# Dividing attention weights by their row sums before they are turned, in a sparse-attention and mixture-of-experts kernel

### What does this kernel compute?

```python
# attention, for 2 batches x 8 heads x 768 tokens x 64 features
scores = where(|i - j| < 16, q @ k.T / 8, -1e9)  ++  (q @ max_over_blocks_of_32(k).T / 8 + log(32))
a = exp(scores - max(scores));  a = a / (sum(a) + 1e-9)
x = a @ (v ++ mean_over_blocks_of_32(v))               # 1536 x 512
# gated feed-forward layer, then a mixture of 8 experts, one for each token
x = (silu(x @ w_gate) * (x @ w_val)) @ w_out
out = gate_w * sigmoid(x @ w_output_gate) * (relu(x @ w1[e]) @ w2[e])
```

### What does the change do?

The exponentials now also accumulate each row's sum (`accum_out`). `invert` on VectorE makes the reciprocals; the weights themselves are multiplied by them before they are turned, on GpSimd for even units (`scale_weights`) and on VectorE for odd ones. In `values` the values are now the stationary operand and the turned weights the moving one, so the product comes with features on partitions; the turns of x go, and ScalarE copies x out by units instead of by tiles. `normalise`, `turn_x` and the tile `x` are gone, and the engines' lists are ordered anew. The core of the diff:

```diff
 # tensor
             def turn_weights(n):
-                pe.wait_ge(exp_done, n + 1)
+                pe.wait_ge(p_scaled[g], t + 1)
             def values(n):
-                need(pe, norm_done, n)
+                need(pe, x_out, n)
                 for h in range(HG):
+                    rows_, at = slice(h % 2 * D, (h % 2 + 1) * D), (PG * g + h // 2) * P
                     for a in range(A):
-                        qs = slice(a * HALF, (a + 1) * HALF)
-                        mm = pe.matmul(ps[qs, PV_B, h * VD:(h + 1) * VD], pT[:, g, h, qs],
-                                       vw[0:SC, A * (t % TPB) + a, HG * g + h, :], start=True, stop=True)
+                        mm = pe.matmul(ps[rows_, PV_B, at + a * HALF:at + (a + 1) * HALF],
+                                       vw[0:SC, A * (t % TPB) + a, HG * g + h, 0:D],
+                                       pT[:, g, h, a * HALF:(a + 1) * HALF], start=True, stop=True)
-            def turn_x(t):
-                pe.wait_ge(norm_done, G * (t + 1))
-                turn(("x", t), x_flat, KT)
 # scalar
+            def copy_x(n):
+                t, g = n // G, n % G
+                act.wait_ge(pv_done, n + 1)
                 need(act, x_split, t)
-                act.activation(xraw[:, :, :], turned(("x", t)), ACT.Copy).then_inc(turn_emptied, 1)
+                act.activation(xraw[:, PG * g:PG * (g + 1), :],
+                               ps[:, PV_B, PG * g * P:PG * (g + 1) * P].rearrange("p (t n) -> p t n", n=P), ACT.Copy)\
+                   .then_inc(x_out, 1)
             def exponentials(n):
                 act.wait_ge(max_ready, n + 1)
+                need(act, rden_done, n - 1)
                 for h in range(HG):
-                    ins = act.activation(sc[:, g, h, :], sc[:, g, h, :], ACT.Exp, bias=nmax[:, g, h:h + 1])
+                    ins = act.activation(sc[:, g, h, :], sc[:, g, h, :], ACT.Exp, bias=nmax[:, g, h:h + 1],
+                                         accum_out=den[:, g, h:h + 1])
             for t in range(TPB - 1):
                 exponentials(G * t + 1)
+                if t > 0:
+                    copy_x(G * t - 1)
                 copy_q(t + 2)
                 exponentials(G * t + 2)
                 copy_weights(G * t + 1)
-                if t > 0:
-                    copy_x(t - 1)
+                copy_x(G * t)
 # vector
-            def normalise(n):
...
+            def invert(n):
+                g = n % G
+                dve.wait_ge(exp_done, n + 1)
+                dve.tensor_scalar(den[:, g, :], den[:, g, :], 1e-9, None, ALU.add).then_inc(den_done, 1)
+                dve.wait_ge(den_done, n + 1)
+                need(dve, p_scaled[g], n // G)
+                dve.reciprocal(rden[:, g, :], den[:, g, :]).then_inc(rden_done, 1)
+                if g == 1:
+                    dve.wait_ge(rden_done, n + 1)
+                    dve.tensor_tensor(sc[:, g, :, :], sc[:, g, :, :], rden[:, g, :].unsqueeze(2).to_broadcast([P, HG, SC]),
+                                      ALU.mult).then_inc(p_scaled[g], 1)
             masked(0)
             masked(1)
+            invert(0)
             for t in range(TPB - 1):
+                invert(G * t + 1)
                 copy_weights(G * t)
-                if t > 0:
-                    normalise(G * t - 1)
                 masked(G * t + 2)
                 masked(G * t + 3)
-                normalise(G * t)
+                invert(G * t + 2)
...
             for n in range(UPB, UNITS):
...
-                if n > UPB:
-                    normalise(n - 1)
+                if n < UNITS - 1:
+                    invert(n + 1)
 # gpsimd
+            def scale_weights(n):
+                pool.wait_ge(rden_done, n + 1)
+                pool.tensor_tensor(sc[:, n % G, :, :], sc[:, n % G, :, :],
+                                   rden[:, n % G, :].unsqueeze(2).to_broadcast([P, HG, SC]), ALU.mult)\
+                    .then_inc(p_scaled[n % G], 1)
+            scale_weights(0)
             place_sums(0, 0, TPB)
...
+            for t in range(TPB):
+                if t > 0:
+                    split_x(t - 1)
+                if t + 1 < TPB:
+                    scale_weights(G * (t + 1))
...
+            for t in range(TPB, NT - 1):
+                low_w(t - TPB + 4)
+                if t > TPB:
+                    split_x(t - 1)
+                scale_weights(G * (t + 1))
```

More of the change, by code:

```diff
@@ L112, in sparse_attention_moe @@
     TURN_ORDER = [("k", i) for i in range(TPB)] + [("q", 0), ("sum", 0), ("q", 1), ("q", 2), ("q", 3)]
[L113 to L122, removed]
+    TURN_ORDER += [("q", t) for t in range(4, TPB + 1)] + [("k", TPB + i) for i in range(TPB)] + [("sum", 1)]
+    TURN_ORDER += [("q", t) for t in range(TPB + 1, NT)]
     TURN = {what: i for i, what in enumerate(TURN_ORDER)}
-    assert len(TURN) == len(TURN_ORDER) == 4 * TPB + 2 + 2 * TPB
+    assert len(TURN) == len(TURN_ORDER) == 4 * TPB + 2
     x2_rows = nc.dram_tensor("x2_rows", [N, DM], F32, kind="Internal").ap()
@@ L219, in sparse_attention_moe @@
         ident = own("ident", [P, P])
-        x = own("x", [P, H, D])
         xraw = own("xraw", [P, KT, P])
         nmax = own("nmax", [P, G, HG])
-        den = own("den", [P, HG])
-        rden = own("rden", [P, HG])
+        den = own("den", [P, G, HG])
+        rden = own("rden", [P, G, HG])
         wr = own("wr", [P, KT, 2 * E])
@@ L304, in sparse_attention_moe @@
         rden_done = sem("rden_done")
-        norm_done = sem("norm_done")
+        p_scaled = [sem(f"p_scaled{g}") for g in range(G)]
+        x_out = sem("x_out")
         x_high = sem("x_high")
@@ L629, in _ @@
                                base=0, pattern=[[1, E], [-1, E]], channel_multiplier=0).then_inc(r_built, 1)
+            def scale_weights(n):
[3 more added lines that the diff above has]
+                    .then_inc(p_scaled[n % G], 1)
             def split_x(t):
                 b, at = t // TPB, tokens(t)
-                pool.wait_ge(turn_emptied, TURN["x", t] + 1)
+                pool.wait_ge(x_out, G * (t + 1))
                 pool.tensor_copy(xTh[b][:, :, at], xraw[:, :, :]).then_inc(x_high, 1)
@@ L657, in place_sums @@
                                      vsum[:, :, :].unsqueeze(1).to_broadcast([NBLK, A, H, VD])).then_inc(sums_out, 1)
+            scale_weights(0)
             place_sums(0, 0, TPB)
[L660 to L666, removed]
+            for t in range(TPB):
[3 more added lines that the diff above has]
+                    scale_weights(G * (t + 1))
+                if t in (TPB - 3, TPB - 2):
+                    low_w(t - (TPB - 3))
+            split_x(TPB - 1)
             low_w(2)
@@ L669, in _ @@
             low_w(3)
+            scale_weights(UPB)
             place_sums(1, 2, TPB)
[L671 to L675, removed]
+            for t in range(TPB, NT - 1):
[3 more added lines that the diff above has]
+                scale_weights(G * (t + 1))
+            low_w(FT - 3)
             split_x(NT - 2)
@@ L756, in turn @@
                 mm.then_inc(turn_filled, 1)
-            x_flat = x[:, :, :].rearrange("p h d -> p (h d)")
             def keep_warm(bank, n):
@@ L937, in _ @@
                 values(n)
-                if t > 0:
-                    turn_x(t - 1)
             n = UPB - 2
@@ L947, in _ @@
             values(n)
-            turn_x(TPB - 2)
             half_step(1)
@@ L953, in _ @@
             half_step(2)
-            turn_x(TPB - 1)
             turn_k(TPB + 2)
@@ L978, in _ @@
                     values(n - 1)
-                if n % G == 1 and n // G > TPB:
-                    turn_x(n // G - 1)
             s = UNIT_STEP + UNITS - UPB
@@ L985, in _ @@
             half_step(2 * s + 2)
-            turn_x(NT - 1)
             for h in range(2 * s + 3, 2 * SPB):
@@ L1170, in copy_q @@
                 act.activation(qT[:, :, :], turned(("q", t)), ACT.Copy).then_inc(turn_emptied, 1)
-            def copy_x(t):
-                act.wait_ge(turn_filled, TURN["x", t] + 1)
+            def copy_x(n):
+                t, g = n // G, n % G
+                act.wait_ge(pv_done, n + 1)
                 need(act, x_split, t)
-                act.activation(xraw[:, :, :], turned(("x", t)), ACT.Copy).then_inc(turn_emptied, 1)
+                act.activation(xraw[:, PG * g:PG * (g + 1), :],
+                               ps[:, PV_B, PG * g * P:PG * (g + 1) * P].rearrange("p (t n) -> p t n", n=P), ACT.Copy)\
+                   .then_inc(x_out, 1)
             def exponentials(n):
@@ L1214, in high_a @@
                 if t == 0:
-                    act.wait_ge(norm_done, UNITS)
+                    act.wait_ge(x_out, UNITS)
                 if t == 1:
@@ L1259, in _ @@
             exponentials(UPB - 1)
+            copy_x(UPB - 3)
             tanh(0)
             copy_weights(UPB - 1)
-            copy_x(TPB - 2)
+            copy_x(UPB - 2)
+            copy_x(UPB - 1)
             copy_k(TPB)
@@ L1266, in _ @@
             tanh(1)
```

(28 more changed lines are left out.)

### What did one profiled run look like?

One profiled execution on the slowest core, in us unless ns is written; L12 is line 12 of the kernel. 1 busy time (PEld: TensorE's weight loads), 2 busy tenths in 40 slices (PEclk: granted clock), 3 DMA queues, 4 the chain that ended last, 5 costly groups with the idle time before them and its releaser, 6 DMA issues.

```text
span 601.1 us, 10149 instructions
## 1 busy us (share of the span) xinstructions
PE 576.8 (96%) x3722; PEld 504.5 (84%) x3723; DVE 222.2 (37%) x430; ACT 213.7 (36%) x397; POOL 203.7 (34%) x175
## 2 busy tenths in 40 slices
PE   7999999999998999999999989998899999999994
PEld 7577888889997888999999978887788888888883
DVE  3496535555447232124622233237591014600000
ACT  5376433445445010132222233131044344343341
POOL 4426251223565200031332214000265445654552
PEclk9999999999999999999999999998999999999998
DMA  9999942211533100012122032300564114211110
GB/s 212 166 216 223 200 101 54 55 37 36 176 115 96 53 35 36 19 35 71 42 65 70 1 135 99 100 35 19 191 206 147 46 42 140 86 36 52 37 53 20
DMA packets 86714, 53.44 MB, mean 89 GB/s; under 512 B 46479, under 2 KB 77199, under 8 KB 86672
## 3 DMA queue, kind: packets, MB, share of 16 engines
q1 hardware_dynamic: 84352, 45.52, 29.3%
q0 software_dynamic: 2320, 7.34, 3.8%
HBM read 46.56 MB, written 6.55 MB: 88 GB/s over the span
## 4 chain that ended last, share of the span: by engine, by line
PE 90%; DVE 4%; issue 2%; DMA 1%; SPq 1%; ACT 1%; POOL 0%; POOLq 0%; DVEq 0%; ACTq 0%
PE ps L851 12%; PE ps L853 11%; PE ps L852 11%; PE ps L1058 8%; PE ps L1060 8%; PE ps L1059 8%; PE ps L866 6%; PE ps L868 6%; PE ps L867 6%; PE ps L755 2%; PE ps L802 2%; PE ps L828 2%; PE ps L1081 2%; PE ps L894 2%; PE ps L763 2%
## 5 line engine op out<-in xcount | busy, mean ns | idle before, releaser
L851 PE MATMUL ps<-xTh,wh 128*128 128x384 f32 x384 | 132.9, 346 | 0.0
L853 PE MATMUL ps<-xTh,wl 128*128 128x384 f32 x384 | 128.8, 335 | 0.0
L852 PE MATMUL ps<-xTl,wh 128*128 128x384 f32 x384 | 128.5, 335 | 0.0
L642 POOL TENSOR_TENSOR wl<-wraw,wh 128x1024 fp32r<-128x1024 f32 x24 | 59.3, 2470 | 186.3 <-ACT wh L1196 186.3
L851 PEld LDWEIGHTS ps<-xTh,wh 128*128 128x128 f32 x384 | 72.1, 188 | 2.5 <-issue 2.0
L852 PEld LDWEIGHTS ps<-xTl,wh 128*128 128x128 f32 x384 | 72.2, 188 | 0.0
L853 PEld LDWEIGHTS ps<-xTh,wl 128*128 128x128 f32 x384 | 72.1, 188 | 0.0
L1209 ACT ACTIVATE th<-ps 128x384 f32<-128x384 f32 x48 | 23.6, 492 | 120.2 <-PE ps L853 120.2
L866 PE MATMUL ps<-woh,ah 128*128 128x512 f32 x144 | 58.1, 403 | 5.0 <-DVE al L1486 2.7
L1472 DVE SCALAR_TENSOR_TENSOR u<-th,ps 128x384 f32<-128x384 f32 x48 | 26.6, 554 | 83.7 <-ACT th L1209 83.7
L868 PE MATMUL ps<-woh,al 128*128 128x512 f32 x144 | 56.7, 394 | 0.0
(11 more groups left out here) (194 smaller groups left out, 907.2 us busy)
## 6 DMA issues: line engine op xcount, KB each, us to landing
staged<-in_moe_w SPq DMA_DIRECT2D x24, 512.0 KB, 4.1
wraw<-in_moe_w_gate SPq DMA_DIRECT2D x24, 256.0 KB, 3.1
wraw<-in_moe_w_val SPq DMA_DIRECT2D x24, 256.0 KB, 3.4
vw<-in_v SPq DMA_DIRECT2D x20, 192.0 KB, 5.1
kraw<-in_k SPq DMA_DIRECT2D x12, 256.0 KB, 4.8
qraw<-in_q SPq DMA_DIRECT2D x12, 256.0 KB, 5.2
vraw<-in_v SPq DMA_DIRECT2D x6, 512.0 KB, 6.5
woraw<-in_moe_w_out SPq DMA_DIRECT2D x12, 256.0 KB, 4.6
```

The source lines that it names most:

```text
L642: pool.tensor_tensor(wl[:, r, :, :], wraw[:, r, :, :], wh[:, r, :, :].bitcast(F32), ALU.subtract)\
L851: pe.matmul(o, wh[:, n % 2, part, col], xTh[b][:, t, tok], start=(t == 0), stop=False)
L852: pe.matmul(o, wh[:, n % 2, part, col], xTl[b][:, t, tok], start=False, stop=False)
L853: mm = pe.matmul(o, wl[:, n % 2, part, col], xTh[b][:, t, tok], start=False, stop=(t == KT - 1))
```

### What were the times without the change?

| What | Before |
|---|---|
| Median of three runs | 602.87 us (602.76 to 603.14) |
| The profiled execution, its own time | 602.97 us |
| Span in the profile, mean granted clock | 601.1 us, 0.991 |
| Busy: PE, PEld, DVE, ACT, POOL | 576.8, 504.5, 222.2, 213.7, 203.7 us |
| Chain that ended last, by engine | PE 90%, DVE 4% |
| 30 to 45 us: PE, DVE, ACT, POOL busy of 15 us | 13.89, 13.83, 11.14, 3.77 us |
| 105 to 120 us: PE, DVE, ACT, POOL busy of 15 us | 15.00, 7.91, 6.49, 4.23 us |

### Did it help?

Change in run time: +3.6%.

The changed kernel takes 625.14 us (four runs, 622.2 to 626.85) where the kernel before takes 603.0 us beside it: 3.64% longer, the ratio of the times being 1.0364 with a 95% interval of 1.0336 to 1.0391. The profiled execution took 626.11 us, its span is 624.3 us, and its mean granted clock 0.969 where it was 0.991.

What follows compares the result with a forecast made beforehand. VectorE was taken to pace the first batch's attention, in a ring with ScalarE, and TensorE the second batch. 602.9 + 7.5 + 2 - 4 + 4.5 = 612.9, with a little for row sums 613.5 us, range 606 to 622.

Steps and rivals of the forecast that it cites:

- That VectorE would wait for the odd unit's exponentials, and a lap grow from 5.0 to 6.5 us: First batch's attention: VectorE's 3.1 us and ScalarE's 3.4 follow each other in a closed ring; over five tiles +7.5 us.
- "a little" at the end: Accumulating the row sums: raises the summed 612.9 us to the predicted 613.5 us.
- About 2 us at the start and end of the stage: First batch's attention: TensorE now also waits there for the sums and GpSimd's scaling, adding about 2 us.
- Eight turns of x worth 4 us: Second batch: eight turns of x leave a busy TensorE, at about 0.5 us each, -4 us.
- Scaling behind GpSimd's split makes TensorE wait about 1 us in four or five tiles: Second batch: GpSimd scales even units after splitting x, ending at 115.4 us where TensorE wanted the weights at 114.86; +4.5 us.
- the two terms: Second batch: the turns of x that go, -4 us, and TensorE's waiting for GpSimd's late scaling, +4.5 us.
- The way to the other side, some 598 us: Ring halves overlap, VectorE's shorter busy time sets the first stage, no scaling is late, turns gain; chance of faster 0.10.

### Why the prediction failed: right in its direction and in one ring, too small in three terms

The main cause of the measured outcome: dividing the weights before they are turned puts sums, reciprocal and scaling between a unit's exponentials and everything that follows, and this closes rings of waits between the engines' lists in the first batch's attention. A pair of units, one lap, took 5.1 us there and now takes 6.94, and the first feed-forward matmul came 14.3 us later, out of 22 us that the kernel lost. In the lists as the change orders them, the ring is VectorE's wait for the odd unit's exponentials, 1.88 us a lap: with that wait left in place and only the one on the scaling taken away, the laps stay at 7.28 us. Behind it lies a second, through the two scalings and TensorE's list, that is no shorter. All with GpSimd's list mended in the second batch, and counted from the first masking of all to the first feed-forward matmul (34.2 us before, 47.7 after): it took 47.6 us with nothing else changed, 49.8 with VectorE's masking moved ahead of its wait, 47.1 with the wait on the scaling taken away, and 42.5 with both. All operations were kept, though where the wait was taken away the scalings wrote another tile and the weights stayed undivided. The kernel with both took 611.86 us, for 618.33 with the wait on the scaling in place.

The second cause is the order of GpSimd's list in the second batch: a rounding of weights that waits for ScalarE stands ahead of the split of x and the scaling. Moved behind them, it gave a kernel of 619.59 us for 625.14. Here lies the forecast's largest miss.

With both waits gone and that order mended, some 10 us of the loss remain. Most of them lie in the first batch (42.5 us for 34.2), where VectorE is then busy 5.8 us of a lap of 6.4 (4.7 of 5.1 before). Its scaling and its addition to the sums run beside GpSimd's split there and take 1.3 us more a lap than by themselves, by estimate all that such a lap has over the one before. No run took this away, and what the start and the end of the batch add was not taken apart.

- **That VectorE would wait for the odd unit's exponentials, and a lap grow from 5.0 to 6.5 us: right, the lap was mis-sized.** It is 6.94 us. VectorE's part is 3.0 us where 3.1 had been summed; ScalarE's, from the even unit's first exponential to the odd unit's last read, is 3.9 where 3.4 had been. The eight reads of the accumulator, 0.36 us for four, were not in the sum of the lap, only as "a little" at the end; without the accumulation the kernel took 618.24 us, 6.9 less, with laps of 6.2 to 6.6 us. The last lap, with a rounding of weights on ScalarE, was 8.88 us. The four laps added 9.4 us where five had been put at 7.5. The forecast saw one ring, and did not see that a second, through GpSimd's scaling and TensorE's list, is as long: moving the masking out of the first gave 625.52 us, no gain, and with GpSimd's list mended too its laps are 7.90 us even at the full granted clock.
- **About 2 us at the start and end of the stage: mis-sized, 4.9 us.** The first even unit after the start was masked 2.6 us later, 0.8 of which came before the stage; from the last even unit's masking to the first feed-forward matmul it took 6.7 us in place of 4.4, TensorE waiting 3.7 us in one piece for GpSimd's last scaling.
- **Eight turns of x worth 4 us: too high.** With GpSimd's list mended, a unit of the second batch that had such a turn took 6.27 us for 6.60, and one without 6.65 for 6.61. That is 0.33 us a turn where 0.5 had been summed, an estimate of 2.6 us for the eight.
- **Scaling behind GpSimd's split makes TensorE wait about 1 us in four or five tiles: the size came out by luck, the path was wrong.** TensorE did wait 4.7 us in four tiles. But the forecast took the time of the split from the kernel before, where the rounding of the weights follows it; in the change the rounding, 2.4 us long and waiting 9.6 us for ScalarE in one tile, stands ahead of split and scaling. With the rounding put behind them, and the scaling still behind the split, TensorE waited for no scaling in the second batch: it was the reciprocals of VectorE that GpSimd waited for, 4.0 us in a tile, and not its own split. The stage took 114.2 us for 121.4, and the kernel 619.59. The late split also delays ScalarE's copy of x, which stands ahead of tanh in ScalarE's list. In all the stage grew by 6.4 us where the two terms had summed to 0.5.
- **The clock was in no term.** TensorE's granted clock, 1.00 all through the first batch before, fell to 0.66 to 0.96 in stretches of 10 us there as it waited. Eight filler matmuls a tile held it at 1.00 and gave 620.64 us, some 3 us less by the ratios to the kernel before, whose intervals overlap; the laps were 6.94 us as without them. So the lower clock follows from the waits and does not make them. With both lists reordered and six fillers it did cost: laps of the same work took 8.27 and 9.14 us at 0.80 and 0.81, and 7.90 at 1.00.
- **The way to the other side, some 598 us, did not come about** because the two halves of the ring follow on each other. Even with both waits gone and GpSimd's list mended the kernel took 611.86 us, as VectorE's scaling then ran beside GpSimd's split and took 1.59 us for 0.66.

### What carries over to other kernels?

Where a step moves from the end of a chain to its middle, add up the chain from one use of a buffer to the next, over every engine that it passes, before counting what each engine saves: here VectorE did a little less (busy 4.5 us a lap for 4.7) and waited 1.88 us a lap. When one ring is found, look for the next of the same length before judging an experiment that opens it: moving VectorE's masking ahead of its wait gained nothing by itself, and 6.3 us (618.13 to 611.86) where the wait on the scaling was gone too. Where a forecast takes a time from the trace of before, check in the diff what now stands ahead of that work: the split of x was late because a rounding had been put before it. In an in-order list, work whose input has long been there should not stand behind work that waits for another engine.

### What did the runs show of the hardware?

- An exponential with an accumulated sum is two instructions on ScalarE. The read is recorded with 189 ns and made four exponentials and their reads take 1.61 us (33.06 to 34.67 us), where four without took 1.25.
- VectorE's multiplication of two SBUF operands, 128x480, took 0.66 us by itself, and 1.00 or 1.59 us where GpSimd's split of x (a cast, then a subtraction) ran at the same time. The Trainium skill, "SBUF — State Buffer", section "SBUF: two separate sides", says that VectorE and GpSimd share one pair of SBUF ports, held for a whole instruction, and counts a VectorE operation with two SBUF inputs among those that take it. The trace agrees: the 1.59 us operation began at 33.81 us, the split beside it had run since 33.62 and ended at 34.88, and VectorE's ended 0.52 us after that, a little under its time alone. The one of 1.00 us, begun at 40.99 us, ended 0.51 us after the cast that ran from 40.87 to 41.48.
- The granted clock fell from 1.00 to between 0.66 and 0.96 over stretches of 10 us from 30 to 70 us, when TensorE waited (for instance 3.71 us before the turn at 63.63 us), and stayed at 1.00 with eight filler matmuls a tile, though not with six a tile in reordered lists (0.83 from 30 to 50 us). A figure between is a mean over the stretch: taken microsecond by microsecond the changed kernel's clock was 0.50 (1.2 GHz) or 1.00 (2.4 GHz) but for the steps where it changed, 0.50 from 63 to 69 us for one.
